# Seven block products in place of eight for the second layer's w_in product

### What does this kernel compute?

```python
def _moe_ref(x, w_in, w_out):            # layer 1
    h = np.maximum(x @ w_in, 0.0)
    return (h * h @ w_out).astype(np.float32)

def _moe2_ref(x, w_in, w_out):           # layer 2
    h = x @ w_in
    g = np.maximum(h, 0.0) + np.log1p(np.exp(-np.abs(h)))
    return (g @ w_out).astype(np.float32)
```

### What does the change do?

Layer 2 now begins with one plain tile of 256 tokens, worked as before but with two hidden chunks in one PSUM bank, and goes on with 4 tiles of 512 tokens. For each of these, hidden chunks u and 8+u are taken together as a unit (32 units). The 2x2 block product of w_in (two chunks by two halves of the 512 inputs) with x (two halves of the inputs by two halves of the tokens) is made of seven products of sums of blocks, in place of eight of the blocks themselves (the Winograd form of Strassen's scheme). GpSimd forms the sums of blocks, of weights once and of x for each tile, and takes lo parts; ScalarE rounds them. The additions behind the products are done partly by accumulating in PSUM, partly by two ScalarE copies (`seed`) and two VectorE additions (`sum_u4`, `sum_c22`) per unit, which TensorE waits for. The sums of weights are kept in SBUF where w_out was, so the rounded w_out (hi and lo) is stored to an HBM scratch and read back, 1 MB per unit, into a ring of two. Outputs of a unit follow five quarter units behind its products. The softplus now works on 512 columns at a time.

```diff
--- before.py
+++ after.py
 FC = FF // P
 G = S // FACTOR
 GH = G // 2
-NT2 = 384
-TILES2 = B * S // NT2
-SUB2 = NT2 // P
+HF = 256
+HS = 2 * HF
+TILES2 = (B * S - HF) // HS
+FH = FC // 2
+UNITS = TILES2 * FH
+SUB2 = HS // P
+SUBP = HF // P
+LAG = 5
 BQ = 96
 NB = NT // BQ
...
@@ -132,19 +137,28 @@
...
+        wo_ring = sb("wo_ring", [P, 2, 2, 2, DM], F32R)
+        xp_hi = at("xp_hi", attention, [P, KC, HF], F32R)
+        xp_lo = at("xp_lo", attention + KC * HF, [P, KC, HF], F32R)
+        xp_raw = at("xp_raw", attention + 2 * KC * HF, [P, KC, HF])
+        g2_hi = sb("g2_hi", [P, 4, HS], F32R)
+        g2_lo = sb("g2_lo", [P, 4, HS], F32R)
+        sp_abs = sb("sp_abs", [P, 2, HS])
+        sp_exp = sb("sp_exp", [P, 2, HS])
+        sp_err = sb("sp_err", [P, 2, HS])
+        y2 = sb("y2", [P, 2, DM])
+        st_b = sb("st_b", [P, DM])
+        p5 = sb("p5", [P, HF])
+        used[0] = 2 * FC * 2 * DM
+        xb = sb("xb", [P, 3, 2, 2, HF], F32R)
+        x2_raw = sb("x2_raw", [P, KC, HS])
+        x2_sum = sb("x2_sum", [P, 3, 2, HF])
+        st_a = sb("st_a", [P, DM])
+        assert used[0] <= attention
         x2_dram = nc.dram_tensor("x2_scratch", [P, KC, B * S], F32, kind="Internal").ap()
+        wo_dram = nc.dram_tensor("wo_scratch", [FH, P, 2, 2, DM], F32, kind="Internal").ap()
...
@@ -510,6 +544,40 @@
             for kc in range(KC):
                 nc.scalar.activation(x_hi[:, T % 2, kc], xs[:, T % 2, kc], ACT.Copy).then_inc(xh_ready, 1)
+        def s_sums(pool, u):
+            pool.wait_ge(st_loaded, 32 * (u + 1))
+            a11, a12, a21, a22 = st_a[:, 0:HF], st_a[:, HF:DM], st_b[:, 0:HF], st_b[:, HF:DM]
+            nc.gpsimd.tensor_tensor(a22, a21, a22, ALU.add).then_inc(st_summed, 1)
+            pool.wait_ge(st_summed, 4 * u + 1)
+            nc.gpsimd.tensor_tensor(a21, a11, a21, ALU.subtract).then_inc(st_summed, 1)
+            pool.wait_ge(st_summed, 4 * u + 2)
+            nc.gpsimd.tensor_tensor(a11, a22, a11, ALU.subtract).then_inc(st_summed, 1)
+            pool.wait_ge(st_summed, 4 * u + 3)
+            nc.gpsimd.tensor_tensor(a12, a12, a11, ALU.subtract).then_inc(st_summed, 1)
+        def s_lo(pool, u):
+            for second in range(2):
+                pool.wait_ge(sh_ready, 2 * u + second + 1)
+                nc.gpsimd.tensor_tensor(s_block(w_lo, u, second), s_source(second),
+                                        s_block(w_hi, u, second).bitcast(F32), ALU.subtract).then_inc(s_ready, 1)
+        def x2_sums(pool, i):
+            pool.wait_ge(x2_loaded, 16 * i)
+            b11, b12 = x2_raw[:, 0:2, 0:HF], x2_raw[:, 0:2, HF:HS]
+            b21, b22 = x2_raw[:, 2:4, 0:HF], x2_raw[:, 2:4, HF:HS]
+            nc.gpsimd.tensor_tensor(x2_sum[:, 0], b22, b12, ALU.subtract).then_inc(x2_summed, 1)
+            pool.wait_ge(x2_summed, 4 * i - 3)
+            nc.gpsimd.tensor_tensor(b12, b12, b11, ALU.subtract).then_inc(x2_summed, 1)
+            pool.wait_ge(x2_summed, 4 * i - 2)
+            nc.gpsimd.tensor_tensor(x2_sum[:, 1], b22, b12, ALU.subtract).then_inc(x2_summed, 1)
+            pool.wait_ge(x2_summed, 4 * i - 1)
+            nc.gpsimd.tensor_tensor(x2_sum[:, 2], b21, x2_sum[:, 1], ALU.subtract).then_inc(x2_summed, 1)
+        def x2_lo(pool, i, b):
+            pool.wait_ge(x2h_ready, 7 * (i - 1) + b + 1)
+            nc.gpsimd.tensor_tensor(x_block(b, 1), x_source(b), x_block(b, 0).bitcast(F32),
+                                    ALU.subtract).then_inc(x2_ready, 1)
...
+        def bank_x(k):
+            return psum[6 - 2 * (k % 2)]
+        def bank_y(k):
+            return psum[7 - 2 * (k % 2)]
+        def step_bank(n):
+            if n < FH:
+                return plain_bank(n)
+            k = (n - FH) // 2
+            return bank_y(k) if (n - FH) % 2 else bank_x(k)
+        def x_block(b, lo):
+            if b < 3:
+                return xb[:, b, lo]
+            at_row = FH + 2 * (b - 3)
+            return (w_lo if lo else w_hi)[:, at_row:at_row + 2, DM + HF:2 * DM]
+        def x_source(b):
+            return (x2_raw[:, 0:2, 0:HF], x2_raw[:, 0:2, HF:HS], x2_sum[:, 1], x2_raw[:, 2:4, 0:HF],
+                    x2_sum[:, 0], x2_raw[:, 2:4, HF:HS], x2_sum[:, 2])[b]
+        def s_block(w, u, second):
+            if second:
+                return w[:, FH + u].rearrange("p (a b) -> p a b", a=2)[:, :, 0:HF]
+            return w[:, u, DM:2 * DM]
...
+            def store_wo(f):
+                sp.wait_ge(*lo_ready2(f))
+                sp.dma_start(wo_dram[f % FH, :, f // FH, 0], w_hi[:, f, DM:2 * DM].bitcast(F32)).then_inc(wo_stored[f], 16)
+                sp.dma_start(wo_dram[f % FH, :, f // FH, 1], w_lo[:, f, DM:2 * DM].bitcast(F32)).then_inc(wo_stored[f], 16)
+            def load_wo(k):
+                if k >= 2:
+                    sp.wait_ge(g2_free, FH + 2 * (k - 2) + 2)
+                sp.dma_start(wo_ring[:, k % 2].bitcast(F32), wo_dram[k % FH]).then_inc(wo_loaded[k % 2], 16)
+            def load_st(u):
+                if u:
+                    sp.wait_ge(s_ready, 2 * u)
+                sp.dma_start(st_a[:], w2[u, :, 0:DM]).then_inc(st_loaded, 16)
+                sp.dma_start(st_b[:], w2[FH + u, :, 0:DM]).then_inc(st_loaded, 16)
...
                 sp.wait_ge(g_free, FC * (TILES - 1) + f + 1)
                 weight_load(sp, f, w2)
+                if f >= 7:
+                    store_wo(f - 7)
             output_store(TILES - 1)
             sp.wait_ge(ys_stored, 16 * KC * TILES)
-            for i in range(TILES2):
-                if i + 1 < TILES2:
-                    sp.wait_ge(x2_ready, KC * (i + 1))
+            load_st(0)
+            load_x2(1)
+            for f in range(FC - 7, FC):
+                store_wo(f)
+            load_st(1)
+            load_st(2)
+            for f in range(FC):
+                sp.wait_ge(wo_stored[f], 32)
+            sp.wait_ge(in_done, FH)
+            load_wo(0)
+            load_wo(1)
+            load_st(3)
+            for k in range(UNITS):
+                i, u = k // FH + 1, k % FH
+                if k >= 2:
+                    load_wo(k)
+                if k < 4:
+                    load_st(4 + k)
+                if u == 0 and i < TILES2:
+                    sp.wait_ge(x2_ready, 7 * i)
                     load_x2(i + 1)
-                store_y2(i)
-            sp.wait_ge(y2_stored, 16 * SUB2 * TILES2)
+                if u == 1:
+                    for q in range(SUBP if i == 1 else SUB2):
...
                     for i in range(NPROD):
                         value_mult(pool, T + 2, i)
+            s_sums(pool, 0)
+            x2_sums(pool, 1)
+            s_lo(pool, 0)
+            x2_lo(pool, 1, B11)
+            x2_lo(pool, 1, T1)
+            x2_lo(pool, 1, T2)
+            s_sums(pool, 1)
+            s_lo(pool, 1)
+            x2_lo(pool, 1, B21)
+            x2_lo(pool, 1, T3)
+            s_sums(pool, 2)
+            x2_lo(pool, 1, B22)
+            s_lo(pool, 2)
+            x2_lo(pool, 1, T4)
+            for u in range(3, FH):
+                s_sums(pool, u)
+                s_lo(pool, u)
+            for i in range(2, TILES2 + 1):
+                x2_sums(pool, i)
+                for b in range(7):
+                    x2_lo(pool, i, b)
...
+            def x2_split_hi(i, b):
+                if b in (B11, B21, B22):
+                    a.wait_ge(x2_loaded, 16 * i)
+                else:
+                    a.wait_ge(x2_summed, 4 * (i - 1) + (0, 2, 3, 0, 1, 0, 4)[b])
+                if i > 1:
+                    a.wait_ge(seg_done, 4 * (FH * (i - 1) - 1) + (1, 1, 2, 2, 3, 3, 4)[b])
+                elif b >= B21:
+                    a.wait_ge(wo_stored[FH + 2 * (b - 3)], 32)
+                    a.wait_ge(wo_stored[FH + 2 * (b - 3) + 1], 32)
+                    if b == T4:
+                        a.wait_ge(early_out, 2)
+                    else:
+                        a.wait_ge(g2_free, 2 * (b - 3) + 2)
+                else:
+                    a.wait_ge(g_free, FC * TILES)
+                nc.scalar.activation(x_block(b, 0), x_source(b), ACT.Copy).then_inc(x2h_ready, 1)
+            def s_hi(u):
+                a.wait_ge(st_summed, 4 * u + 4)
+                a.wait_ge(g2_free, u + 1)
+                a.wait_ge(wo_stored[u], 32)
+                a.wait_ge(wo_stored[FH + u], 32)
+                for second in range(2):
+                    nc.scalar.activation(s_block(w_hi, u, second), s_source(second), ACT.Copy).then_inc(sh_ready, 1)
...
+            def seed(k):
+                a.wait_ge(seg_done, 4 * k + 1)
+                a.wait_ge(h2_free, FH + 2 * k - 2 if k >= 2 else (5, 7)[k])
+                nc.scalar.activation(bank_y(k)[:, 0:HF], bank_x(k)[:, 0:HF], ACT.Copy).then_inc(seeded, 1)
+                if k:
+                    a.wait_ge(c22_ready, k)
+                nc.scalar.activation(p5[:], bank_x(k)[:, HF:HS], ACT.Copy).then_inc(p5_ready, 1)
...
+            softplus_parts(2)
+            weight_hi(a, FC - W2_LAG + 1, 1)
```

(247 more changed lines are left out.)

111 lines of the change are left out of this document (56 added, 55 removed).

### What did one profiled run look like?

The page is one execution under the profiler, slowest core; times in us unless marked ns, Lnnn a source line. Parts: engine busy times, 40 slices in busy tenths (PEclk is TensorE's granted clock), DMA queues, the critical chain, the costliest instruction groups (busy, mean ns, idle before and its releaser), DMA issues.

```text
span 906.7 us, 15100 instructions
## 1 busy us (share of the span) xinstructions
PE 895.6 (99%) x5875; PEld 837.6 (92%) x5875; DVE 608.1 (67%) x1058; ACT 440.2 (49%) x1073; POOL 331.7 (37%) x160
## 2 busy tenths in 40 slices
PE   9999899999999999999999999999999999999998
PEld 7888899999999999999999998999989999899897
DVE  4677767766765776645145977767767777677675
ACT  5557455644546445453466634434444434434433
POOL 8679978688585976856100000000000000000000
PEclk9999999999999999999999999999999999999999
DMA  9654142221414221100155400200200200200000
GB/s 313 220 192 146 44 163 85 73 83 67 151 71 137 84 71 42 45 27 1 57 153 168 117 1 1 70 1 1 70 1 0 71 1 1 70 1 1 36 1 35
DMA packets 22038, 65.15 MB, mean 72 GB/s; under 512 B 2272, under 2 KB 9440, under 8 KB 21968
## 3 DMA queue, kind: packets, MB, share of 16 engines
q1 hardware_dynamic: 21968, 64.20, 21.2%
HBM read 54.76 MB, written 9.44 MB: 71 GB/s over the span
## 4 chain that ended last, share of the span: by engine, by line
PE 94%; POOL 3%; DVE 1%; issue 1%; ACT 0%; DMA 0%; ACTq 0%; POOLq 0%; DVEq 0%
PE bank L1437 22%; PE bank L1451 22%; PE bank L665 21%; PE bank L714 21%; PE bank L290 2%; POOL prod L466 2%; PE bank L560 1%; POOL w_lo L743 1%; PE bank L608 1%; PE bank L487 1%; PE bank L633 1%; PE bank L299 0%; PE bank L377 0%; DMA qk_first<-in_qk_grp 0%; DVE w_lo L743 0%
## 5 line engine op out<-in xcount | busy, mean ns | idle before, releaser
L665 PE MATMUL bank<-x_hi,w_hi 128*128 128x288 f32 x508 | 155.1, 305 | 3.7 <-DVE g_lo L703 3.7
L466 POOL TENSOR_TENSOR prod<-sc,vt 128x1344 f32<-128x1344 f32 x42 | 134.8, 3236 | 59.1 <-DVE sc L454 50.5
L714 PE MATMUL bank<-g_hi,w_hi 128*128 128x288 f32 x512 | 151.5, 296 | 0.0
L714 PE MATMUL bank<-g_hi,w_lo 128*128 128x288 f32 x512 | 151.0, 295 | 0.0
L714 PE MATMUL bank<-g_lo,w_hi 128*128 128x288 f32 x512 | 150.9, 295 | 0.0
L703 DVE TENSOR_TENSOR g_lo<-bank,g_hi 128x288 fp32r<-128x288 f32 x128 | 58.1, 455 | 138.3 <-ACT g_hi L698 138.2
L665 PE MATMUL bank<-x_lo,w_hi 128*128 128x288 f32 x508 | 150.6, 297 | 0.0
L665 PE MATMUL bank<-x_hi,w_lo 128*128 128x288 f32 x508 | 150.5, 296 | 0.0
L1111 ACT ACTIVATE sp_abs<-bank 128x384 f32<-128x384 f32 x96 | 46.9, 489 | 194.4 <-PE bank L1437 194.3
L420 POOL TENSOR_TENSOR prod<-qt,kt 128x1344 f32<-128x1344 f32 x42 | 130.5, 3115 | 24.1 <-DVE sc L427 20.5
L1437 PE MATMUL bank<-x_lo,w_hi 128*128 128x384 f32 x384 | 129.9, 338 | 0.0
(11 more groups left out here) (110 smaller groups left out, 1632.9 us busy)
## 6 DMA issues: line engine op xcount, KB each, us to landing
w_raw<-in_w SPq DMA_DIRECT2D x32, 512.0 KB, 4.0
qk<-in_qk_grp SPq DMA_DIRECT2D x12, 576.0 KB, 4.8
kt<-in_k_loc SPq DMA_DIRECT2D x7, 960.0 KB, 4.8
vt<-in_v_loc SPq DMA_DIRECT2D x7, 960.0 KB, 4.8
vg<-in_v_grp SPq DMA_DIRECT2D x16, 320.0 KB, 3.5
x_scratch<-ys SPq DMA_DIRECT2D x32, 144.0 KB, 3.2
x_raw<-x_scratch SPq DMA_DIRECT2D x6, 768.0 KB, 4.6
out<-y SPq DMA_DIRECT2D x18, 256.0 KB, 2.0
```

The lines of the kernel that those rows point to most:

```text
L466: nc.gpsimd.tensor_tensor(dst, pb, win, ALU.mult).then_inc(prod_ready[m % 2], 1)
L665: last = nc.tensor.matmul(h_ps[f % 2][:, 0:NT], w[:, f, wc], x[:, T % 2, kc], start=(kc == 0 and i == 0), stop=(kc == KC - 1 and i == 2))
L714: last = nc.tensor.matmul(y_ps[d][:, 0:NT], w[:, f, wc], g[:, f % 2], start=(f == 0 and i == 0), stop=(f == FC - 1 and i == 2))
```

### How fast was the old version?

| what | value |
| --- | --- |
| time, median of 3 executions | 906.87 us (904.68 to 909.57) |
| span of the profiled execution | 906.7 us |
| PE busy | 895.6 us, 99% of the span |
| DVE (VectorE) busy | 608.1 us, 67% |
| ACT (ScalarE) busy | 440.2 us, 49% |
| POOL (GpSimd) busy | 331.7 us, 37%, none of it in the second half of the span |
| chain that ended last | PE 94%; lines 1437 and 1451 (layer 2) 22% each, lines 665 and 714 (layer 1) 21% each |
| granted TensorE clock | full in all 40 slices |
| mean DMA rate | 72 GB/s |

### Did it help?

New time over old: 1.031, so slower.

The changed kernel takes 934.76 us (930.23 to 937.68, median of 4) against 905.9 us for the kernel before in the same runs (median of 4): ratio 1.031, 95% interval [1.027, 1.035]. The forecast was 897 us, 888 to 908.

The account below looks back on a forecast made before the run. TensorE's issue time was taken to bound layer 2. Its 20 us gain, less 6 us at the units' start, 3 us at the end and 1 us at tile boundaries, made 10 us less: 897 us, range 888 to 908.

Parts of the forecast that it names:

- TensorE's issue time, 20 us less: Layer 2's matmul starts were to sum to 383.2 us in place of 403.2, with 10.6 us per unit.
- VectorE's price of 0.69 us per operation: Softplus step on 512 columns, estimated from 559 ns at 384; about 8.6 us per unit, so steady units should run dense.
- 6 us of waits at the start of the units: GpSimd's first sums and lo parts, about 30 us chained with ScalarE and loads, were to cost 6 us of waits.
- small waits at tile boundaries, 1 us: Between tiles of layer 2, small waits were to cost 1 us.
- the end, 3 us more: Last unit's softplus with nothing to hide behind, and four outputs through two buffers, were to cost 3 us more.
- The other side: Each unit's products, seed, addition and softplus overrun 10.6 us by 0.7, 22 us over 32 units; about 919 us; slower: 0.16.

### Why was the prediction wrong?

**The main cause.** The changed kernel is slower because its added work on GpSimd (sums of blocks and their lo parts) and the order of its output stores leave TensorE waiting at the start of the seven-product units and at the tile boundaries. Beyond dense issue (TensorE starting one matmul right behind the other) the changed kernel's profile shows 51.6 us: 12.3 from layer 1's end to the first seed (the copy that follows a unit's first products), 13.5 in the next seven units, 19.5 at three tile boundaries, 6.3 at the end. The kernel before has 3.5 us of that kind. With GpSimd's operations cut to 8 columns, and all waits, loads and matmul sizes kept, the time fell from 934.8 to 910.2 us. With the stores issued ahead of the 1 MB load of w_out in place of behind it, it fell to 926.1 us. With both it was 893.6 us, 12 us below the kernel before (ratio 0.9861 [0.9824, 0.9898]), but the narrowed sums leave out work that a complete kernel needs. So these two account for 41 us, more than the 29 us by which the change lost. The forecast had put 6 us on the start of the units and 1 us on the boundaries.

**Right: TensorE's issue time, 20 us less.** A unit is one set of seven products with its outputs, and there are 32. The forecast gave 10.6 us for a unit, from starts 232 ns apart at 512 columns and an estimate of 119 ns at 256. Measured: 256-column matmuls start 120 ns apart (862.04, 862.16, 862.28 in the timeline), and undisturbed units are 10.59 us apart. Without what lies beyond dense issue, the profiled executions are 881.2 us against 903.2 before, 22 us less. Seven products in place of eight do give TensorE what was counted.

**Wrong where it mattered: VectorE's price of 0.69 us per operation, and so 8.6 us of work in a unit's 10.6.** Away from GpSimd the step holds: VectorE has 7.9 us of work in a unit, somewhat less than estimated, and 17 of 31 units ran dense. But the price came from a stretch in which GpSimd was idle, and it was used for the whole of the new layer 2, where the change puts GpSimd beside VectorE at the start and at every tile boundary. There VectorE's operations with both inputs in SBUF, six per unit, took up to 1.67 in place of 0.69 us. Thirty additions put on GpSimd, which nothing waited for, raised the same operations to 1.41 us, a unit's VectorE work to 13.1 and 14.6 us, above the 10.6 us of matmuls, and these two units from 10.6 to 14.7 and 16.3 us, at no more DMA traffic; an operation with one input in PSUM stayed at 0.68 us. The Trainium skill, page "SBUF — State Buffer", section "Who interferes with whom", says that a VectorE instruction with two SBUF inputs contends with a GpSimd instruction that reads SBUF, because its second input comes through a read interface shared with GpSimd, and that the port pair which the two share is an exclusive lock. The trace agrees: a VectorE operation that started at 736.26, during one of GpSimd's, ended 0.55 us after GpSimd's ended at 737.38.

**Wrong: 6 us of waits at the start of the units.** This was the largest miss, 25.8 us. GpSimd's 30 us of first sums were sized about right (from 512 to 544 it did two of eight pairs of weight sums, the sums of x and five of its seven lo parts), but the loss was 12.3 us before the first seed and 13.5 in the next seven units. It was taken for a latency that ends once. In fact each of the eight pairs of weight sums goes through one buffer (load 3 to 5 us, four sums 3.6 us, rounding, two lo parts 3 us), which is about one unit of time, and it runs beside a VectorE that it slows. With GpSimd cut to 8 columns the 25.8 us became 3.9. With the stores issued first, moving ScalarE's rounding of the sums behind the softplus as well gained nothing (927.4 against 926.1 us): it brought the first seed 8.8 us earlier, and the next seven distances grew by 9.6 us. How the 25.8 us split between the length of GpSimd's chain and the slowed VectorE is not shown by an experiment: a run that left the sums narrow and loaded GpSimd there with additions lost 13.1 us in those units, but delayed the sums as well. The changed kernel's chain of waits suggests the greater part for the first: it runs through the loads of weights and GpSimd's sums up to 584 us, where 19.8 of the 25.8 us have been lost (the 12.3 and 7.5 in the first two distances), and through VectorE's softplus behind that.

**Part of the same loss: the clock.** TensorE's granted clock stood at 1.00 all through layer 2 in the kernel before. In the changed kernel it is 0.83, 0.74, 0.74, 0.83 in the four windows of 10 us from 530 on, 0.91 in 610 to 630 and 0.83 in 850 to 860, which makes about 24 us at the lower of the two levels (1.2 GHz of 2.4), each time after TensorE had stood. In these stretches 512-column starts are 0.43 us apart in place of 0.23. That is at most 12 us, contained in the losses above. With GpSimd narrowed and the stores first, only 3.4 us of it remain in layer 2 before its end.

**Wrong: small waits at tile boundaries, 1 us.** They cost 19.5 us. The last and the first unit of a tile lose 0.5 and 1.7 us with GpSimd making its x sums and lo parts; with GpSimd narrowed the two together ran dense (10.9 and 10.3 us). The second loses 3.4 to 4.9 us: the output goes through two buffers, the third copy needs the first store landed, and that store was issued 0.4 us behind a 1 MB load. The forecast counted the two buffers for the kernel's end only, where no load is in front of them. At the first boundary the first store took 6.2 us to land behind the load; ahead of it the first two took 2.0 and 2.5. The Trainium skill, page "DMA: Bandwidth & Descriptors", section "Queues, rings and completion order", says that each DMA engine consumes the descriptors of a ring in their order; by that the store's share on an engine starts behind the load's. The trace agrees: with the two exchanged and the same bytes moved, ScalarE's waits for stores fell from 22 to 6.6 us and the time by 8.7 us.

**Right: the end, 3 us more.** It was 6.3 us beyond dense issue, where the kernel before has 3.5, so 2.8 us more.

**The other side, as it was put,** was that every unit overruns by 0.7 us, 22 us in all, for a time of about 919 us. It had the direction right. The distances between units did overrun, by 33.0 us, but not in that way: 17 of 31 are dense to within 0.02 us, and the loss lies in the others. The time was 16 us above it.

### What carries over to other kernels?

When a change moves work to an idle engine, price the neighbours again with that engine at work: VectorE's times in a stretch without GpSimd do not hold beside it, above all for operations with two inputs in SBUF. The elementwise stage here filled 75% of the bottleneck's time (7.9 us of 10.6), which left no room for operations that doubled. And a small store whose buffer is waited for should be issued ahead of a large load on the same queue, or have buffers enough to outlast it.

### What did the runs show of the hardware that was not expected?

- GpSimd's operations took longer too: the 512-column subtraction that makes a lo part took 1.26 us at least and up to 1.75 us beside VectorE.
- VectorE's cast of 512 columns from SBUF stayed at 0.43 us beside the added GpSimd load, while its addition of a constant went from 0.42 to 0.88 us on the mean; beside GpSimd's sums and lo parts the cast did take up to 1.33 us at times. Why these differ wasn't tried.
- A GpSimd operation of 8 columns still took 0.20 to 0.65 us.
